# Layer 1's 256-token tile: both parts of x or g side by side in one 512-column product, halves added by VectorE

## What was changed

The high and low parts of x, and of g, become the two halves of one tensor. In tile 2 of layer 1 alone, the high weights meet both halves in one product of 512 columns, which lands in a whole PSUM bank; the low weights meet the high half in a product of 256 columns, added to the bank's first half. VectorE adds the bank's halves: for `up` into `hidden`, where `relu` then works in place, and for `sums` when the tile's four banks are evicted, of which ScalarE took two before. On VectorE `gate_lo` comes ahead of `scaled_square` in this tile.

```diff
@@ -32,6 +32,10 @@
 NT = len(TILES)
 LAYER2_ORDER = [0, 1, 3, 4, 2]
 MAXTOK = max(n for _, n in TILES)
+
+
+JOINED = 2
+assert [t for t, (_, n) in enumerate(TILES) if 2 * n <= MAXTOK] == [JOINED]
 
 
 EARLY = KD
@@ -105,10 +109,11 @@
 
 
         acts = sb("acts", [P, KD, TOKENS])
-        x_hi = sb("x_hi", [P, KD, MAXTOK], F32R)
-        x_lo = sb("x_lo", [P, KD, MAXTOK], F32R)
-        g_hi = sb("g_hi", [P, 2, MAXTOK], F32R)
-        g_lo = sb("g_lo", [P, 2, MAXTOK], F32R)
+
+        x_parts = sb("x_parts", [P, KD, 2, MAXTOK], F32R)
+        g_parts = sb("g_parts", [P, 2, 2, MAXTOK], F32R)
+        x_hi, x_lo = x_parts[:, :, 0, :], x_parts[:, :, 1, :]
+        g_hi, g_lo = g_parts[:, :, 0, :], g_parts[:, :, 1, :]
         ident = sb("ident", [P, P])
         row_max = sb("row_max", [P, BLOCKS])
         row_sum = sb("row_sum", [P, BLOCKS])
@@ -196,6 +201,7 @@
         x_split = sem("x_split")
         x_used = sem("x_used")
         pre_ready = sem("pre_ready")
+        joined_added = sem("joined_added")
         relu_done = sem("relu_done")
         gate_done = sem("gate_done")
         g_hi_done = sem("g_hi_done")
@@ -231,11 +237,15 @@
 
         def evicted(T, d):
 
+
+            if T == JOINED:
+                return y_dve, 2 * T + d + 1
+            more = 2 * (T > JOINED)
             if T < NT:
-                return (y_act, y_dve)[d % 2], 2 * T + d // 2 + 1
+                return (y_act, y_dve)[d % 2], 2 * T + (-more, more)[d % 2] + d // 2 + 1
             if T < 2 * NT - 1:
-                return y_act, 2 * NT + KD * (T - NT) + d + 1
-            return (y_act, y_dve)[d % 2], (2 * NT + KD * (NT - 1), 2 * NT)[d % 2] + d // 2 + 1
+                return y_act, 2 * NT - more + KD * (T - NT) + d + 1
+            return (y_act, y_dve)[d % 2], (2 * NT - more + KD * (NT - 1), 2 * NT + more)[d % 2] + d // 2 + 1
 
         @block.sync
         def _(sp):
@@ -393,6 +403,11 @@
                 if d == KD - 1:
                     last.then_inc(pre_ready, 1)
 
+
+            def joined_products(bank, w_hi, w_lo, parts, start, stop):
+                nc.tensor.matmul(bank.rearrange("p (a n) -> p a n", a=2), w_hi, parts, start=start, stop=False)
+                return nc.tensor.matmul(bank[:, 0:parts.shape[-1]], w_lo, parts[:, 0, :], start=False, stop=stop)
+
             def up(T, f):
                 n = KF * T + f
                 layer, first = T // NT, T % NT == 0
@@ -415,10 +430,14 @@
                     if f == 0 and T > 0:
                         pe.wait_ge(x_split, KD * (T - 1) + d + 1)
                     w_hi, w_lo = up_hi[:, f // 2, d, col], up_lo[:, f // 2, d, col]
-                    xh, xl = x_hi[:, d, 0:width(T)], x_lo[:, d, 0:width(T)]
-                    nc.tensor.matmul(y, w_hi, xh, start=d == 0, stop=False)
-                    nc.tensor.matmul(y, w_hi, xl, start=False, stop=False)
-                    last = nc.tensor.matmul(y, w_lo, xh, start=False, stop=d == KD - 1)
+                    if T == JOINED:
+                        last = joined_products(pre[:, buf, :], w_hi, w_lo, x_parts[:, d, :, 0:width(T)],
+                                               d == 0, d == KD - 1)
+                    else:
+                        xh, xl = x_hi[:, d, 0:width(T)], x_lo[:, d, 0:width(T)]
+                        nc.tensor.matmul(y, w_hi, xh, start=d == 0, stop=False)
+                        nc.tensor.matmul(y, w_hi, xl, start=False, stop=False)
+                        last = nc.tensor.matmul(y, w_lo, xh, start=False, stop=d == KD - 1)
                     if f == KF - 1 and d < KD - 1:
                         last.then_inc(x_used, 1)
                 last.then_inc(pre_ready, 1)
@@ -434,11 +453,15 @@
                         pe.wait_ge(*evicted(T - 1, d))
                     col = slice(d * P, (d + 1) * P)
                     w_hi, w_lo = down_hi[:, f // 2, f % 2, col], down_lo[:, f // 2, f % 2, col]
-                    gh, gl = g_hi[:, f % 2, 0:width(T)], g_lo[:, f % 2, 0:width(T)]
-                    y = sums[:, d, 0:width(T)]
-                    nc.tensor.matmul(y, w_hi, gh, start=f == 0, stop=False)
-                    nc.tensor.matmul(y, w_hi, gl, start=False, stop=False)
-                    last = nc.tensor.matmul(y, w_lo, gh, start=False, stop=f == KF - 1)
+                    if T == JOINED:
+                        last = joined_products(sums[:, d, :], w_hi, w_lo, g_parts[:, f % 2, :, 0:width(T)],
+                                               f == 0, f == KF - 1)
+                    else:
+                        gh, gl = g_hi[:, f % 2, 0:width(T)], g_lo[:, f % 2, 0:width(T)]
+                        y = sums[:, d, 0:width(T)]
+                        nc.tensor.matmul(y, w_hi, gh, start=f == 0, stop=False)
+                        nc.tensor.matmul(y, w_hi, gl, start=False, stop=False)
+                        last = nc.tensor.matmul(y, w_lo, gh, start=False, stop=f == KF - 1)
                     if f == KF - 1 and d < KD - 1:
                         last.then_inc(y_ready, 1)
                 last.then_inc(down_done, 1)
@@ -585,10 +608,15 @@
 
             def relu(T, f):
                 n = KF * T + f
-                act.wait_ge(pre_ready, n + 1)
-                if n >= 2:
-                    act.wait_ge(g_ready, n - 1)
-                nc.scalar.activation(hidden[:, f % 2, 0:width(T)], pre[:, f % 2, 0:width(T)], ACT.Relu).then_inc(relu_done, 1)
+                r = hidden[:, f % 2, 0:width(T)]
+                if T == JOINED:
+                    act.wait_ge(joined_added, f + 1)
+                    nc.scalar.activation(r, r, ACT.Relu).then_inc(relu_done, 1)
+                else:
+                    act.wait_ge(pre_ready, n + 1)
+                    if n >= 2:
+                        act.wait_ge(g_ready, n - 1)
+                    nc.scalar.activation(r, pre[:, f % 2, 0:width(T)], ACT.Relu).then_inc(relu_done, 1)
 
             def gate_hi(n):
                 act.wait_ge(gate_done, n + 1)
@@ -649,7 +677,7 @@
                     if f == KF - 1:
                         split_x(T + 1)
                         relu(T, f)
-                    if f == LAG1 - 1 and T > 0:
+                    if f == LAG1 - 1 and T > 0 and T - 1 != JOINED:
                         y_out(T - 1, 0)
                         y_out(T - 1, 2)
                     if T == 0 and (T, f) in SPLIT_AT:
@@ -778,6 +806,23 @@
                         dve.wait_ge(down_done, KF * (T + 1))
                     nc.vector.tensor_copy(acts[:, d, cols_of(T)], sums[:, d, 0:width(T)]).then_inc(y_dve, 1)
 
+            def y_out_joined(T):
+                for d in range(KD):
+                    if d < KD - 1:
+                        dve.wait_ge(y_ready, 3 * T + d + 1)
+                    else:
+                        dve.wait_ge(down_done, KF * (T + 1))
+                    nc.vector.tensor_reduce(acts[:, d, cols_of(T)], sums[:, d, :].rearrange("p (a n) -> p n a", a=2),
+                                            AXIS_X, ALU.add).then_inc(y_dve, 1)
+
+
+            def add_joined(f):
+                n, w = KF * JOINED + f, width(JOINED)
+                dve.wait_ge(pre_ready, n + 1)
+                dve.wait_ge(g_ready, n - 1)
+                nc.vector.tensor_reduce(hidden[:, n % 2, 0:w], pre[:, n % 2, :].rearrange("p (a n) -> p n a", a=2),
+                                        AXIS_X, ALU.add).then_inc(joined_added, 1)
+
 
             def scaled_square(n):
                 h = hidden[:, n % 2, 0:width(n // KF)]
@@ -861,17 +906,26 @@
                     step = KF * T + f
                     if step == 1:
                         gate_lo(0)
-                    if f < KF - 1:
-                        scaled_square(step)
-                    if step > 1:
+                    if T == JOINED:
+                        add_joined(f)
                         gate_lo(step - 1)
+                        if f < KF - 1:
+                            scaled_square(step)
+                    else:
+                        if f < KF - 1:
+                            scaled_square(step)
+                        if step > 1:
+                            gate_lo(step - 1)
                     if f == KF - 1:
                         split_x(T + 1)
                         scaled_square(step)
                     if T == 0 and (T, f) in SPLIT_AT:
                         w_lo(SPLIT_AT[T, f])
                     if f == LAG1 - 1 and T > 0:
-                        y_out(T - 1)
+                        if T - 1 == JOINED:
+                            y_out_joined(T - 1)
+                        else:
+                            y_out(T - 1)
                     if step in VALUES_AT:
                         att_store(VALUES_AT[step])
                     if step in SCORES_AT:
```

## What the kernel has to compute

```python
# attention within chunks of 64 tokens, per head; then two dense layers over 2304 tokens
scores = (q_c @ k_c^T) / sqrt(64);  attn = softmax(scores);  x = attn @ v_c     # x: 2304 x 512
h = x @ w_in                      # layer 1: 512 -> 2048
g = s * relu(h) ** 2 + b
x = g @ w_out                     # 2048 -> 512
h = x @ w2_in                     # layer 2
g = h * tanh(softplus(h))
out = g @ w2_out
```

## The kernel as it stood

| what | before |
|---|---|
| median of the runs | 838.14 us |
| profiled execution: time, span | 838.0 us, 836.2 us |
| busy: TensorE, VectorE, ScalarE | 830.4, 541.9, 354.1 us |
| granted TensorE clock, mean | 1.0 |
| the 256-token tile, layer 1, mean of one: relu, g_hi (ScalarE) | 383 ns, 503 ns |
| the same: scaled square, g_lo (VectorE) | 485 ns, 481 ns |

### One profiled run, no edit

The page is one execution under the profiler, slowest core; times in us unless marked ns, Lnnn a source line. Parts: engine busy times, 40 slices in busy tenths (PEclk is TensorE's granted clock), DMA queues, the critical chain, the costliest instruction groups (busy, mean ns, idle before and its releaser), DMA issues.

```text
span 836.2 us, 12379 instructions
## 1 busy us (share of the span) xinstructions
PE 830.4 (99%) x5093; PEld 701.0 (84%) x5093; DVE 541.9 (65%) x924; ACT 354.1 (42%) x617; POOL 6.2 (1%) x10
## 2 busy tenths in 40 slices
PE   9999999999999999999999999999999999999998
PEld 7888888888998888888888888888888888888898
DVE  6756653435545333344558888877887778777887
ACT  4534432223333222333454545544464446444554
POOL 2000000000000000000000000000000000000000
PEclk9999999999999999999999999999999999999999
DMA  9542211001111100012220000100010001000100
GB/s 331 186 135 81 88 39 38 19 21 38 40 39 38 38 14 1 1 51 93 87 73 1 26 25 1 51 1 0 1 51 0 1 1 40 11 2 1 50 2 27
DMA packets 16985, 36.45 MB, mean 44 GB/s; under 512 B 1696, under 2 KB 7584, under 8 KB 16928
## 3 DMA queue, kind: packets, MB, share of 16 engines
q1 hardware_dynamic: 16928, 35.66, 12.5%
HBM read 30.93 MB, written 4.72 MB: 43 GB/s over the span
## 4 chain that ended last, share of the span: by engine, by line
PE 98%; DVE 2%; ACT 0%; issue 0%; DVEq 0%
PE sums L439 16%; PE sums L440 16%; PE sums L441 16%; PE pre L419 15%; PE pre L420 15%; PE pre L421 15%; PE pre L372 1%; PE pre L342 1%; PE pre L354 1%; PE pre L472 0%; DVE row_max L731 0%; PE pre L386 0%; DVE acts L734 0%; PE pre L392 0%; PE pre L387 0%; DVE row_sum L745 0%
## 5 line engine op out<-in xcount | busy, mean ns | idle before, releaser
L439 PE MATMUL sums<-g_hi,down_hi 128*128 128x512 f32 (+1 forms) x636 | 236.1, 371 | 0.3 <-DVE g_lo L798 0.3
L441 PE MATMUL sums<-g_hi,down_lo 128*128 128x512 f32 (+1 forms) x636 | 234.4, 369 | 0.0
L440 PE MATMUL sums<-g_lo,down_hi 128*128 128x512 f32 (+1 forms) x636 | 234.4, 369 | 0.0
L419 PE MATMUL pre<-x_hi,up_hi 128*128 128x512 f32 (+1 forms) x632 | 233.8, 370 | 0.0
L421 PE MATMUL pre<-x_hi,up_lo 128*128 128x512 f32 (+1 forms) x632 | 232.4, 368 | 0.0
L420 PE MATMUL pre<-x_lo,up_hi 128*128 128x512 f32 (+1 forms) x632 | 232.3, 368 | 0.0
L785 DVE SCALAR_TENSOR_TENSOR area<-area,s_col 128x512 f32<-128x512 f32 (+1 forms) x80 | 55.9, 698 | 194.2 <-ACT area L591 193.9
L591 ACT ACTIVATE area<-pre 128x512 f32<-128x512 f32 (+1 forms) x80 | 44.2, 553 | 226.2 <-PE pre L421 224.7
L439 PEld LDWEIGHTS sums<-g_hi,down_hi 128*128 128x128 f32 x636 | 119.9, 189 | 21.1 <-DVE g_lo L798 0.5
L441 PEld LDWEIGHTS sums<-g_hi,down_lo 128*128 128x128 f32 x636 | 119.9, 188 | 20.0
L440 PEld LDWEIGHTS sums<-g_lo,down_hi 128*128 128x128 f32 x636 | 119.9, 189 | 19.4
(11 more groups left out here) (81 smaller groups left out, 557.8 us busy)
## 6 DMA issues: line engine op xcount, KB each, us to landing
area<-qk_dram SPq DMA_DIRECT2D x16, 512.0 KB, 3.7
area<-w_in_dram SPq DMA_DIRECT2D x12, 512.0 KB, 3.5
area<-w_out_dram SPq DMA_DIRECT2D x10, 512.0 KB, 3.5
out_dram<-acts SPq DMA_DIRECT2D x16, 256.0 KB, 2.2
area<-v_dram SPq DMA_DIRECT2D x15, 256.0 KB, 3.9
acts<-w_out_dram SPq DMA_DIRECT2D x6, 512.0 KB, 4.7
acts<-w_in_dram SPq DMA_DIRECT2D x4, 512.0 KB, 5.5
acts<-qk_dram SPq DMA_DIRECT2D x2, 512.0 KB, 5.3
```

What stands on the lines that cost most here:

```text
L419: nc.tensor.matmul(y, w_hi, xh, start=d == 0, stop=False)
L439: nc.tensor.matmul(y, w_hi, gh, start=f == 0, stop=False)
L440: nc.tensor.matmul(y, w_hi, gl, start=False, stop=False)
L441: last = nc.tensor.matmul(y, w_lo, gh, start=False, stop=f == KF - 1)
```

## Timing with the edit

About level: a run takes 0.2% more time than it did.

| what | before | after |
|---|---|---|
| median (13 runs each, beside one another) | 838.03 us (837.73 to 838.33) | 839.66 us (839.22 to 841.32) |
| profiled execution: time, span | 838.0, 836.2 us | 839.31, 837.5 us |
| first product of the tile to the first `down` product of the next tile | 64.54 us (202.31 to 266.85) | 65.44 us (202.27 to 267.71) |
| start of the last product to the end of the span | 3.83 us | 4.28 us |
| busy: TensorE, VectorE, ScalarE | 830.4, 541.9, 354.1 us | 829.9, 553.2, 353.4 us |

The kernel is 1.63 us slower: ratio 1.002, 95% interval 1.0012 to 1.0027. The two profiled executions differ by 1.31 us, and two places hold all of it: 0.90 us are lost from the tile to the next, nothing between there and the last product, and 0.45 us behind the last product (the tile itself began 0.04 us earlier).

What follows compares the result with a forecast made beforehand. The prediction took TensorE to bound the kernel: 838.14 us, less 1.6 us saved on products, plus 1.7 us of waits for VectorE, gave about 838.2 us, range 836.5 to 840.2, with 0.71 for within 0.2%.

Steps and rivals of the forecast that it cites:

- TensorE sets the time, and there is no slack in it: Whole kernel: TensorE bounds it; the chain that ended last runs through it for 98% of the span.
- The joined form saves 1.6 us: TensorE, the tile's 128 triples: one wide with one narrow product takes 0.346 us, three narrow 0.359; about 1.6 us saved.
- The addition takes 0.68 us, and ordinary steps have room for it: VectorE before each ReLU: adding halves takes about 0.68 us; ordinary steps still fit, with 0.45 us to spare.
- the case of 842 us: VectorE's additions: pairs 256 elements apart take twice the reduction's time, every step overruns by about 0.2 us; about 842 us.
- Two normalisations cost 0.5 to 0.6 us each: Twice in the tile a softmax normalisation holds VectorE 1.85 us; the next add queues, TensorE waits 0.5 to 0.6 us.
- The split of the next x costs 0.55 us: Tile's end, VectorE: the split queues behind the last add and a g_lo, 1.3 us later; TensorE waits some 0.55 us.
- Evictions on VectorE hide behind the up-products: Evictions moved to VectorE have some 2.7 us of up-products to hide behind; no loss counted.
- Nothing else changes: Rest of the kernel, unstated: the sum holds only 1.6 us saved and 1.7 lost, with no term for the program's end.

## Afterwards

### Why the prediction held, and which terms were off

The forecast was 838.2 us, within 0.2% likeliest, with a range to 840.2 us; measured were 839.66 us, 1.63 us more than before, inside the range and, at 0.19%, at the very edge of 0.2%. The sum came to a change of almost nothing, with a gain put twice too large and the end left out; that the time still fell within 0.2% was partly luck. The mechanism was the forecast one, and it is the main cause: VectorE's additions cost TensorE more in waits than the joined products save. With VectorE's new work alone, the products left as they were, the 256-token tile took 1.63 us longer (from its first product to the first `down` product of the next tile); with the joined products alone it took 0.82 us less; both together, 0.90 us longer. A further 0.45 us came at the end of the program, from the start of the last product on, which the forecast did not have.

- **TensorE sets the time, and there is no slack in it.** Right. It had no wait in the tile before, and what the tile lost was found unchanged, at 0.87 us later than before, at every product up to the last.
- **The joined form saves 1.6 us.** The direction was right, the size twice too large: 0.82 us. This is the term that failed first. The price of a wide product was read from a long stretch of wide products, 0.227 us; beside narrow ones it mostly took 0.236, so that a wide and a narrow product took 0.353 us together and not 0.346, against 0.359 for three narrow ones. The Trainium skill's page "TensorE: Matmul & The Clock Gate", section "Back-to-back issue gap", gives 262 and 518 cycles for isolated products of 256 and 512 columns, that is a fixed share of about 2.5 ns a product. By that, as an estimate, 128 products fewer would save 0.3 us; the traces show 0.8.
- **The addition takes 0.68 us, and ordinary steps have room for it.** Right: 689 ns a piece, and TensorE had no wait in the ordinary steps. That the two halves lie 256 elements apart cost nothing, so the case of 842 us did not come about.
- **Two normalisations cost 0.5 to 0.6 us each.** The size was about right, half a microsecond each with VectorE's new work alone and 0.63 and 0.65 us in the changed kernel (against the joined products alone), but the place was only half seen. TensorE waited first for the normalised rows it was to transpose, 0.4 us in the changed kernel, and the rest came behind it: the transposes and the next `up` and `down` products each took 0.06 to 0.1 us longer.
- **The split of the next x costs 0.55 us.** About right in size, 0.67 us with VectorE's new work alone. The reason given, that it queues behind the last addition, was incomplete: with the split put ahead of that addition, the wait only fell from 0.62 to 0.36 us. The rest is, by the timeline, the chain from the addition one step earlier, 3.56 us long, which holds the next high parts of g and x back on ScalarE.
- **Evictions on VectorE hide behind the up-products.** Right: TensorE's waits show none for them.
- **Nothing else changes.** The sum took this without saying it, and this step failed: the span's end came 0.45 us later after the last product. ScalarE's ReLUs lost one wait each, and an 8 KB packet of instructions, on a queue whose last packet had come before 824 us in the kernel before, now ran at 835.0 to 835.7 us, among the last stores. The last store took 2.3 us to land instead of 1.8. With 16 waits put back, one ahead of each of the tile's ReLUs, the packet was gone from there and the end was 3.81 us long instead of 4.28. How the packet holds the stores up is not shown. The Trainium skill's page "Runtime: NRT & Kernel Launch", section "Instruction fetch mechanics", says that crossing a block of instructions is mostly hidden; here it was not, by 0.45 us, as its transfer fell among stores that the end of the program waits for.

So the sum had 1.6 saved against 1.7 lost; the runs have 0.82 saved, 1.63 lost and 0.45 at the end. That makes 1.26 us, and the two profiled executions differ by 1.31. The remaining 0.3 us to 1.63 is the distance of the profiled execution of the changed kernel, 839.31 us, from its median.

With both the normalisations and the split placed in VectorE's idle time, and the instruction packet out of the end, the same joined products ran in 837.15 us, 1.00 us under the kernel before beside it (the interval of the ratio, 0.9981 to 0.9999, is only just clear of 1): what the change has to give, once its waits are gone.

### What to carry to other kernels

Where TensorE is busy all the time, a saving on it is worth only what no other engine's queue gives back: go through that engine's program step by step and look for the crowded steps, not for the mean. Added work in an in-order queue costs nothing if it lies where the engine waits for another anyway, and its full price where something that the bound engine needs stands behind it. Read a pace from the mixture in which the instruction will run, and look behind the last product too: a change of a stream's length far from the end can show there.

### What the runs showed of the hardware that was not expected

A wide product (512 columns) and a narrow one (256) together ran at two paces, 0.353 and 0.346 us, at the same granted clock of 1.0, in stretches of some 7 to 10 us. In the faster one both products were about 2% shorter, 0.232 and 0.115 us against 0.236 and 0.117. The changed kernel had it between 227 and 237 us; the kernel in which only the split of the next x was moved had not, with the same products. What decides it is open. Narrow products by themselves ran at 0.120 us throughout.

An 8 KB instruction packet that falls among the last stores costs the span 0.3 to 0.6 us: from the start of the last product to the end of the span, four kernels with it took 4.14 to 4.45 us, four without 3.81 to 3.87. In each of the four, packets of the stores trail behind the rest.
